# Splitting two weight chunks beside attention instead of four, and reordering the first products of the last layer

### What does this kernel compute?

```python
# attention: softmax(q k^T / 8 + bias, masked) v, keys: the first 8 and the last 96
h = np.maximum(xt @ w_tok1, 0.0) @ w_tok2            # tokens: 768 -> 256 -> 768
u = x + h.transpose(0, 2, 1)
x = u + np.maximum(u @ w_ch1, 0.0) @ w_ch2           # channels: 512 -> 1536 -> 512
theta = x @ w_theta                                  # 512 x 512
zr, zi = x * np.cos(theta), x * np.sin(theta)
u = x + w_tok_r @ zr + w_tok_i @ zi                  # 768 x 768 each, over tokens
out = u + np.maximum(u @ w_ch, 0.0)                  # 512 x 512, the last layer
```

### Which lines change?

Two chunks instead of four are loaded and split beside attention: the two of the token layer, loaded with tiles 0 and 2 (before: four, with tiles 0, 1, 4 and 7). Chunks 2 and 3 (`CH1`, first two) follow behind attention with the rest, with chunk 6 between them. In the last layer the order within a group becomes: all products with the high part of `u`, then those with its low part, with a wait for the high part of each 128 channels ahead of its products. In the second batch the first two groups go to banks 6 and 7, and the waits follow the banks.

```diff
+LAST_BANK = [[0, 1, 2, 3, 0, 1, 2, 3], [6, 7, 0, 1, 2, 3, 6, 7]]
-ORDER = [0, 1, 2, 3, 6, 7, 4, 8, 5, 9] + list(range(10, 20))
-BESIDE = [0, 1, 4, 7]
+ORDER = [0, 1, 2, 6, 3, 7, 4, 8, 5, 9] + list(range(10, 20))
+BESIDE = [0, 2]
...
-                    dve.scalar_tensor_tensor(raw[:, cols], bank[i % 4][:, 0:SC], 0.0, raw[:, cols], ALU.max,
+                    dve.scalar_tensor_tensor(raw[:, cols], bank[LAST_BANK[b][i]][:, 0:SC], 0.0, raw[:, cols], ALU.max,
...
             def last_channels(b, i):
 
                 c, d = divmod(i, KD)
-                pe.wait_ge(u2_done, b * U2B + KD + i % 4 + 1)
-                if i >= 4:
-                    pe.wait_ge(out_done, b * OUTB + i - 3)
+                at = LAST_BANK[b][i]
+                if at < 4:
+                    pe.wait_ge(u2_done, b * U2B + KD + at + 1)
+                if at in LAST_BANK[b][:i]:
+                    before = i - 1 - LAST_BANK[b][:i][::-1].index(at)
+                    pe.wait_ge(out_done, b * OUTB + before + 1)
+
+                def product(k_, w, u, first, last):
+                    return pe.matmul(bank[at][:, 0:SC],
+                                     w_at(CHAN_AT[k_ // 2], w, k_ % 2 * DM + d * P, P),
+                                     S_(u, k_, c * SC, SC), start=first, stop=last, skip_group_check=True)
+
+                for k_ in range(KD):
+                    if d == 0:
+                        pe.wait_ge(u2_hi, b * OUTB + c * KD + k_ + 1)
+                        if b == 0 and c == 0:
+                            wait_weight(SLOTS + CHAN + k_ // 2)
+                    product(k_, 0, 0, k_ == 0, False)
+                    product(k_, 1, 0, False, False)
                 for k_ in range(KD):
                     if d == 0:
                         if (c, k_) in U2_POOL:
                             pe.wait_ge(u2_lo_pool, b * len(U2_POOL) + U2_POOL.index((c, k_)) + 1)
                         else:
                             pe.wait_ge(u2_lo, b * len(U2_DVE) + U2_DVE.index((c, k_)) + 1)
-                        if b == 0 and c == 0:
-                            wait_weight(SLOTS + CHAN + k_ // 2)
-                    mm = three(pe, bank[i % 4][:, 0:SC],
-                               lambda a: w_at(CHAN_AT[k_ // 2], a, k_ % 2 * DM + d * P, P),
-                               lambda a: S_(a, k_, c * SC, SC), k_ == 0, k_ == KD - 1)
+                    mm = product(k_, 0, 1, False, k_ == KD - 1)
                 mm.then_inc(o2_ready, 1)
```

### What did one profiled run look like?

The page is one execution under the profiler, slowest core; times in us unless marked ns, Lnnn a source line. Parts: engine busy times, 40 slices in busy tenths (PEclk is TensorE's granted clock), DMA queues, the critical chain, the costliest instruction groups (busy, mean ns, idle before and its releaser), DMA issues.

```text
span 530.0 us, 8298 instructions
## 1 busy us (share of the span) xinstructions
PE 509.2 (96%) x3092; PEld 473.3 (89%) x3092; DVE 271.3 (51%) x671; ACT 181.8 (34%) x466; POOL 142.0 (27%) x137
## 2 busy tenths in 40 slices
PE   2899989999999999999999999999999999999997
PEld 2789879877999999987999999998888899888887
DVE  6998999836211232136211144327775574664452
ACT  4888889842111112112211123532222230321120
POOL 3675676429910000000400004550220130000040
PEclk9999999999999999999999999999999999999999
DMA  7755655403510000000300003240000011000002
GB/s 262 263 171 196 204 196 191 140 2 120 158 41 0 1 1 0 2 0 1 121 0 1 0 1 120 63 136 0 2 0 1 1 61 61 0 1 0 1 31 89
DMA packets 9257, 35.02 MB, mean 66 GB/s; under 512 B 1152, under 2 KB 3200, under 8 KB 7808
## 3 DMA queue, kind: packets, MB, share of 16 engines
q1 hardware_dynamic: 9216, 34.48, 19.1%
HBM read 31.33 MB, written 3.15 MB: 65 GB/s over the span
## 4 chain that ended last, share of the span: by engine, by line
PE 87%; DVE 8%; issue 3%; ACT 2%; DMA 1%; DVEq 0%; ACTq 0%
PE bank L270 75%; PE bank L1120 4%; PE bank L1083 3%; PE bank L1101 2%; DVE wsplit L769 1%; DVE scores L854 1%; PE bank L1193 1%; PE bank L1220 1%; DVE wsplit L780 1%; PE bank L1148 1%; ACT probs L624 1%; DMA counts<-both_counts 1%; ACT probsT L578 1%; DVE act_raw L796 0%; DVE gprobsT L803 0%
## 5 line engine op out<-in xcount | busy, mean ns | idle before, releaser
L270 PE MATMUL bank<-split,wsplit 128*128 128x384 f32 x768 | 142.5, 337 | 0.8 <-DVE act_raw L1029 0.8
L270 PEld LDWEIGHTS bank<-split,wsplit 128*128 128x128 f32 x768 | 133.7, 188 | 1.0 <-DVE act_raw L1029 1.0
L270 PE MATMUL bank<-hid,wsplit 128*128 128x384 f32 (+1 forms) x648 | 126.4, 344 | 0.1
L270 PEld LDWEIGHTS bank<-hid,wsplit 128*128 128x128 f32 x648 | 113.3, 188 | 4.0 <-issue 0.7
L270 PE MATMUL bank<-wsplit,zs 128*128 128x512 f32 (+1 forms) x576 | 104.1, 340 | 0.0
L270 PEld LDWEIGHTS bank<-wsplit,zs 128*128 128x128 f32 x576 | 89.1, 188 | 13.3
L989 DVE SCALAR_TENSOR_TENSOR hid<-bank,hid 128x384 fp32r<-128x384 f32 x48 | 26.7, 557 | 140.4 <-ACT hid L703 140.4
L703 ACT ACTIVATE hid<-bank 128x384 fp32r<-128x384 f32 x48 | 23.6, 491 | 143.4 <-PE bank L270 143.4
L556 POOL TENSOR_TENSOR wsplit<-wraw,wsplit 128x1536 fp32r<-128x1536 f32 (+1 forms) x16 | 51.7, 3235 | 75.3 <-ACT wsplit L664 74.4
L555 POOL CAST wsplit<-wraw 128x1536 fp32r<-128x1536 f32 (+1 forms) x10 | 13.0, 1298 | 139.0 <-PE bank L270 132.8
L624 ACT ACTIVATE probs<-scores,nmax 128x232 f32<-128x232 f32 (+1 forms) x96 | 44.7, 467 | 14.9 <-DVE nmax L854 14.2
(11 more groups left out here) (101 smaller groups left out, 496.7 us busy)
## 6 DMA issues: line engine op xcount, KB each, us to landing
wraw<-weights SPq DMA_DIRECT2D x16, 768.0 KB, 4.2
qk_raw<-qk SPq DMA_DIRECT2D x11, 1056.0 KB, 4.9
vt<-v SPq DMA_DIRECT2D x12, 256.0 KB, 2.7
out<-act_raw SPq DMA_DIRECT2D x16, 192.0 KB, 1.9
wraw<-weights SPq DMA_DIRECT2D x4, 512.0 KB, 3.7
qk_raw<-qk SPq DMA_DIRECT2D x1, 792.0 KB, 5.5
vg<-v_first SPq DMA_DIRECT2D x2, 256.0 KB, 5.5
qk_raw<-qk SPq DMA_DIRECT2D x1, 264.0 KB, 3.4
```

The costliest lines, as they stand in the source:

```text
L270: mm = pe.matmul(dst, lhs(a), rhs(c), start=first and i == 0, stop=last and i == 2, skip_group_check=True)
```

### How fast was the old version?

| | us |
|---|---|
| median of 3 runs | 531.62 (531.45 to 532.12) |
| the profiled execution | 531.81 |
| its span in the profile | 530.0 |
| PE busy | 509.2 (96%) |
| DVE busy | 271.3 (51%) |
| ScalarE (ACT) busy | 181.8 (34%) |
| POOL busy | 142.0 (27%) |

### What was expected?

It took VectorE to be as tight as TensorE in attention, with PE setting the pace in other stretches. From 531.6 us it took off 2.2 us (slices) and 0.8 us (last layer): 528.6 us, range 526.4 to 531.2.

### What happened to the run time?

The kernel now needs 0.57% less time.

The changed kernel takes 528.65 us (528.60 to 529.02, four runs), beside 531.71 us (531.45 to 532.12, four runs) for the kernel before. The ratio is 0.9943, 95% interval 0.9926 to 0.9961: about 3.0 us less, against a forecast of 528.6 us. The profiled execution has a span of 527.2 us, beside 530.0 us.

The account below looks back on a forecast made before the run.

Parts of the forecast that it names:

- The slices: In attention, removing 12 of POOL's 24 slices disturbs DVE less: at most 5.3 us, under half coming through, 2.2 us.
- The price per meeting: In attention, 0.44 us for each POOL slice that meets a DVE operation, at most 12 * 0.44 = 5.3 us.
- the cast that the prediction looked at: In attention, DVE's cast of the queries: 0.73 us while POOL's subtraction of 1.61 us runs, 0.29 us without it.
- The chunks behind attention: Behind attention, POOL stays full some 9 us more, but PE shouldn't wait for weights: cost about 0.
- The last layer: Second batch's last layer: bank 6 and high parts first remove PE's idle 0.82 us, 0.8 us less; first batch gains nothing.

Follow-up runs that it names:

- added wait: Kernel with new banks and old order of products, plus a wait for VectorE's low parts ahead of the second batch's last layer: 529.27 us, ratio 0.9954 to 532.17 us.
- split only: Kernel before with only the new order of chunks and two chunks beside attention, the last layer as before: 529.49 us, ratio 0.9952 to 532.09 us.

### Why was the prediction right?

The main cause: POOL's slices of weight splitting made DVE stand still in attention. A slice is one POOL instruction that rounds or subtracts 512 columns of a chunk. With half of the slices attention takes 1.9 us less from DVE's read of the first tile's result to that of the last (80.48 us instead of 82.40 us), and the token layer starts 1.72 us earlier in the profile; timed alone, this part took 2.6 us off (529.49 us beside 532.09 us, ratio 0.9952, 0.9938 to 0.9965). The rest is the last layer's first bank: alone it took 1.0 us off (531.06 us, ratio 0.9983, 0.9973 to 0.9992). The two sum to 3.6 us, and together they measured 3.0 us (0.9926 to 0.9961); the intervals allow both.

The traces put it more closely than the times. In all seven profiles with two chunks in whole slices beside attention, each slice done once, the stretch from the first to the last of these reads is 80.48 to 80.50 us, and 82.40 us in both with four chunks. What comes before the first read varies: 27.49 to 28.50 us in the seven. So their token layers start between 108.80 and 109.81 us, and 1.72 us is one draw. What sets this start-up isn't shown. The execution's time less the token start is 420.6 us in the three profiles with the old banks and no added wait, and 419.5 to 419.8 us in the seven with the new banks and neither a missing weight nor an added wait. That is 0.8 to 1.1 us for the last layer, and nothing for the later splitting.

**The slices (2.2 us predicted).** Right in mechanism, and near in size (1.9 us by the traces, 2.6 us timed alone). The prediction took 0.44 us for each slice that meets a DVE instruction, 5.3 us at most, and let under half come through. Take as a meeting each DVE cast, copy or subtraction in attention (in the kernel with the slices twice also one addition) that lasted more than 0.1 us above its own median, and as lost what it took above the median:

| kernel | slice instructions | meetings | lost by DVE, us | first to last read, us | token start, us |
|---|---|---|---|---|---|
| before | 24 | 15 | 8.65 | 82.40 | 111.25 |
| changed | 12 | 8 | 4.44 | 80.48 | 109.53 |
| one chunk beside attention | 6 | 5 | 2.62 | 79.63 | 108.01 |
| slices twice | 24 | 18 | 9.79 | 83.89 | 112.70 |
| slices of half the size | 24 | 10 | 2.44 | 78.60 | 107.72 |

DVE lost 4.2 us less, and 1.9 us of it, 46%, shortened attention. Part of the way to PE shows in its list of waits, before and after: PE waited for `gprobsT`, which follows DVE's copy of `gprobs`, 1.7 us less.

```profile
PE bank L1148 <- DVE gprobsT L803: 2.6, 4, 0.9
```

```profile
PE bank L1149 <- DVE gprobsT L804: 0.9, 2, 0.5
```

The timeline of the changed kernel shows two meetings that are left, each beginning while POOL works:

```profile
91.54 1.28 POOL L514 TENSOR_TENSOR wsplit<-wraw,wsplit 128x512 fp32r<-128x512 f32 x1
...
97.50 1.27 POOL L516 TENSOR_TENSOR wsplit<-wraw,wsplit 128x512 fp32r<-128x512 f32 x1
```

```profile
92.08 0.82 DVE L787 COPY gprobs<-probs 128x128 f32<-128x128 f32 x1
...
97.82 1.25 DVE L770 TENSOR_TENSOR wsplit<-qk_raw,wsplit 128x272 fp32r<-128x272 f32 x1
```

The copy, 0.22 us alone, and the subtraction, 0.43 us alone, end just behind POOL's instruction. In all fourteen profiles each lengthened cast ended 0.14 to 0.16 us, each subtraction on keys 0.29 to 0.30 us and each copy 0.08 to 0.09 us behind the end of the POOL instruction that ran when it began, however long it had waited. So DVE stood still; it was not slowed in proportion.

The price per meeting was set too low: 4.2 us over 7 meetings is 0.6 us, not 0.44. Before the change a subtraction lost 0.81 us on average and the cast that the prediction looked at 0.37 us. Fewer meetings than slices made up for it: of the 12 slices taken away six subtract (1.28 us each) and six only round (0.61 us each). All twelve subtracting slices of the kernel before ran into a DVE instruction, all six of the changed kernel did, and in each of the two kernels just one rounding slice. The other meetings, two and one, were with POOL's low queries.

What else in attention could have done it is out. Two loads of 768 KB more, with the slices left at 12, took 528.59 us. No list of waits shows PE waiting there for POOL's low queries. Each slice instruction done twice took 532.48 us. That last kernel cost 3.8 us where the halved slices (also 24 instructions) gained 1.9 us, so the number of instructions doesn't give the cost. Nor does POOL's own work: 12 whole slices are 11.4 us of it and 24 halved ones 13.6 us (by the medians), and attention was shorter with the latter. With halved slices a meeting cost 0.24 us on average, with whole ones 0.56 us (the rows of the table above): the length of each instruction counts. That the place among DVE's instructions counts too is likely, from the 15 and 18 meetings of the two kernels with 24 whole slices, but was not tried by itself.

The Trainium skill's page "SBUF — State Buffer" (section "Who interferes with whom") says that VectorE and GpSimd share a pair of ports under a lock: the one that starts first keeps it for its whole instruction, and the one that waits can be a VectorE subtraction with both inputs in SBUF, beside a GpSimd instruction that reads SBUF, or a copy or cast in a mode that uses both ports. The traces agree for the subtraction: a subtraction of 0.69 us took 3.91 us beside one of GpSimd of 3.78 us that had begun 0.41 us earlier. That the casts and copies here were in such a mode is not shown, only that they waited too.

**The chunks behind attention (cost 0 predicted).** Right. PE never waited for a weight in the changed kernel, and with the old order of chunks (2, 3, 6) it took 528.61 us, the same. POOL works on, 10.36 us of the 20 us from 145 to 165 us instead of 2.27 us, while PE stays at 20.00 us. The limit is close, though: with only one chunk beside attention PE waited 2.4 us for the second, and it took 531.47 us (530.1 us in the two executions with a granted clock of 0.999). Splitting it earlier, beside VectorE's low parts of the tiles, only turned this wait into one for VectorE (1.2 and 0.9 us in one kernel, 2.6 us in the other; 530.82 and 531.77 us, or 530.4 and 530.6 us at the full clock).

**The last layer (0.8 us predicted).** Right in size, right about the bank, wrong about the order. The prediction said that bank 6 and the high parts first together free PE. With the new banks and the old order of products the kernel took 528.75 us, the whole gain; with the high parts first and the old banks 529.77 us, none of it. The low parts never held PE: POOL's were done before the mixing ended, and DVE's are needed only from the seventh product on.

**What the prediction didn't see** is a change of pace inside the last layer. The gap between two weight loads ahead of its second batch went from 1.22 to 0.12 us, which is 1.1 us and not 0.8. Then 0.32 us went back, since the 96 products took 16.73 us instead of 16.41 us from first to last weight load. In the first batch the profiled execution gained 0.3 us by the opposite change of pace.

### What carries over to other kernels?

Before giving GpSimd work to do "for free" beside a busy VectorE, look at VectorE's longest times of one instruction, not at its mean: one form at 433 ns in the median and 1,527 ns at most is a VectorE that stood still for GpSimd. Give GpSimd fewer such instructions there, or shorter ones (halving the slices alone took 1.9 us more off, the best time of the study at 526.76 us), and move the rest to where VectorE has slack, as long as they are ready in time. When a layer waits at its start, ask which of its waits ends last: here a free bank was worth 1 us, and the reordered products nothing.

### What did the runs show of the hardware that was not expected?

The stream of 384-column products of the last layer ran at one of two paces, 173.3 or 176.7 ns from one weight load to the next, at a granted clock of 1.00 in the windows shown. The pace held for a whole group of 48 or 96 products and followed neither the banks nor the order. In the second batch it was 173.3 ns in the four kernels in which a pause of 1.0 to 1.2 us between weight loads came first (before; split only; high parts first with the old banks; the added wait), and 176.7 ns in all ten that came to it without one. In the first batch, always entered without a pause, both paces occurred, so the pause isn't the whole rule. Since 96 products at the slower pace cost 0.32 us, the kernel with the added wait, whose gap between weight loads was 0.9 us longer, was only about 0.5 us slower (529.27 beside 528.75 us, from two sets of runs). What sets the pace stays open.
